# The second expert 12 and 14 slots behind the first layer in place of 13 and 15

**Trace summary.** How to read it: one execution, slowest core, us unless ns; L and a number is a source line. 1 busy time by engine, 2 the same in 40 slices (tenths; PEclk the granted TensorE clock), 3 DMA queues, 4 the chain that set the end, 5 groups by cost and what they waited for, 6 DMA issues and landing times.

```text
span 1191.8 us, 16208 instructions
## 1 busy us (share of the span) xinstructions
PE 1175.8 (99%) x4658; PEld 812.0 (68%) x4658; DVE 1072.0 (90%) x1126; ACT 1079.1 (91%) x1323; POOL 635.2 (53%) x490
## 2 busy tenths in 40 slices
PE   8999999999999999999999999999999999999998
PEld 3776666667667676666766767667676767667665
DVE  3799989999999999999999999999999999999940
ACT  4599989999999999999999999999999999999963
POOL 0121456556646656555665565565566565556565
PEclk9989999999999999999999999999999999999999
DMA  9830024545445444445445445454454554454440
GB/s 372 312 96 9 1 67 100 125 116 133 116 120 128 124 116 123 115 124 129 122 113 132 121 118 131 109 130 116 124 132 107 133 124 115 124 127 123 115 100 17
DMA packets 63043, 144.70 MB, mean 121 GB/s; under 512 B 7144, under 2 KB 47656, under 8 KB 61096
## 3 DMA queue, kind: packets, MB, share of 16 engines
q0 software_dynamic: 27072, 57.27, 27.3%
q1 hardware_dynamic: 35944, 87.09, 19.0%
HBM read 23.42 MB, written 6.39 MB: 25 GB/s over the span
## 4 chain that ended last, share of the span: by engine, by line
PE 77%; DVE 10%; issue 6%; ACT 4%; DMA 3%; DVEq 0%; ACTq 0%; SPq 0%; POOLq 0%
PE acc L616 23%; PE acc L546 8%; PE hid L588 6%; PE hid L590 6%; PE hid L589 6%; PE hid L522 6%; PE hid L523 6%; DVE work L917 3%; DVE work L885 3%; PE acc L559 3%; PE acc L555 3%; PE acc L554 3%; DVE work L899 3%; ACT work L699 1%; PE acc L441 1%
## 5 line engine op out<-in xcount | busy, mean ns | idle before, releaser
L961 POOL TENSOR_TENSOR work<-work 128x960 f32<-128x960 f32 x208 | 370.9, 1783 | 248.5 <-DVE work L917 108.2
L616 PE MATMUL acc<-work,wout_sb 128*128 128x480 f32 x832 | 368.3, 565 | 0.0
L885 DVE TENSOR_TENSOR work<-work,hid 128x960 f32<-128x960 f32 x208 | 238.7, 1148 | 32.6 <-ACT work L699 32.4
L899 DVE SCALAR_TENSOR_TENSOR work<-work,coef_den 128x960 f32<-128x960 f32 x208 | 260.2, 1251 | 0.0
L890 DVE SCALAR_TENSOR_TENSOR work<-work,coef,hid 128x960 f32<-128x960 f32 x208 | 252.5, 1214 | 6.5
L917 DVE SCALAR_TENSOR_TENSOR work<-work,coef 128x960 f32<-128x960 f32 x208 | 251.9, 1211 | 5.9 <-ACT work L732 4.2
L729 ACT ACTIVATE work<-hid 128x960 f32<-128x960 f32 x208 | 204.0, 981 | 33.0 <-PE hid L590 32.2
L616 PEld LDWEIGHTS acc<-work,wout_sb 128*128 128x128 f32 x832 | 157.1, 189 | 102.4 <-issue 89.0
L522 PE MATMUL hid<-q_att,aw_hi 113*128 113x480 f32 x416 | 224.0, 539 | 1.8 <-DVE work L890 1.7
L699 ACT ACTIVATE work<-hid,coef 128x960 f32<-128x960 f32 x208 | 225.3, 1083 | 0.0
L724 ACT ACTIVATE work<-work 128x960 f32<-128x960 f32 x208 | 211.2, 1015 | 2.2 <-DVE work L899 2.2
(11 more groups left out here) (126 smaller groups left out, 1291.0 us busy)
## 6 DMA issues: line engine op xcount, KB each, us to landing
g_lo<-work SPq DMA_DIRECT2D x141, 240.0 KB, 2.7
g_lo<-g_neg POOLq DMA_DIRECT2D x141, 240.0 KB, 3.2
pair_lo<-work SPq DMA_DIRECT2D x45, 480.0 KB, 2.8
pair_lo<-pair_neg POOLq DMA_DIRECT2D x45, 480.0 KB, 4.4
outT<-w_in_sb SPq DMA_DIRECT2D x26, 240.0 KB, 3.4
work<-v SPq DMA_DIRECT2D x6, 1024.0 KB, 8.3
work<-qT SPq DMA_DIRECT2D x12, 480.0 KB, 4.2
work<-kT SPq DMA_DIRECT2D x5, 1024.0 KB, 7.2
```

The lines of the kernel that those rows point to most:

```text
L616: mm = nc.tensor.matmul(acc2[:, 0:TILE], wout2_sb[:, 2 * po + c, :], rbuf[:, (j - LAG_OUT2) % R_BUFS, c, :], start=(po == 0 and c == 0), s ...
L885: nc.vector.tensor_tensor(u, u, h, ALU.mult).then_inc(v_ready, 1)
L899: nc.vector.scalar_tensor_tensor(out=q, in0=y, scalar=B_RATIO, in1=y, op0=ALU.add, op1=ALU.mult).then_inc(den1_ready, 1)
L961: nc.gpsimd.tensor_tensor(r, r, r, ALU.mult).then_inc(sq_ready, 1)
```

**Starting point.**

| what | value |
|---|---|
| time, median of 3 | 1194.66 us (1194.55 to 1196.75) |
| time of the profiled execution | 1193.8 us |
| its span | 1191.8 us |
| TensorE busy | 1175.8 us (99%) |
| VectorE busy | 1072.0 us (90%) |
| ScalarE busy | 1079.1 us (91%) |
| GpSimd busy | 635.2 us (53%) |
| mean granted TensorE clock | 0.996 |
| share of TensorE in the chain that ended last | 77% |

**Reference program.**

```python
def _attn_ref(q, k, v, agents):
    scale = 1.0 / np.sqrt(q.shape[-1])
    def sm(a, b):
        s = scale * (a @ b.transpose(0, 2, 1))
        s = s - s.max(-1, keepdims=True)
        e = np.exp(s)
        return e / (e.sum(-1, keepdims=True) + 1e-09)
    return (sm(q, agents) @ (sm(agents, k) @ v))

def _moe_ref(x, w_in, w_out, a, b):
    h = x @ w_in
    h2 = h * h
    P = a[0] + a[1] * h + a[2] * h2 + a[3] * h2 * h
    Q = 1.0 + np.abs(b[0]) * np.abs(h) + np.abs(b[1]) * h2
    return (P / (Q + 1e-6)) @ w_out

def _moe2_ref(x, w_in, w_out, s, b):
    r = np.maximum(x @ w_in, 0.0)
    return (s * (r * r) + b) @ w_out

out = _moe2_ref(_moe_ref(_attn_ref(q, k, v, agents)))   # weights left out
```

**Change tried.** The hidden layer of the second expert runs 12 slots behind the first layer, its square 13 (it follows as LAG_HID2 + 1) and its output sum 14. A tile's first hidden matmul of the second expert comes in place 4 of the slots in place of place 5, one slot behind the slot in which the first expert ends that tile. The column sums of the second weights move a slot earlier with it. There are 13 query score steps for 12 slots: steps_of gives slot 11 the last two. The loop has one slot less at its end.

```diff
--- before.py
+++ after.py
@@ -69,9 +69,9 @@
 
 LAG_OUT1 = 4
 LAG_NEG = 2
-LAG_HID2 = 13
+LAG_HID2 = 12
 LAG_SQ = LAG_HID2 + 1
-LAG_OUT2 = 15
+LAG_OUT2 = 14
 COLSUM_SLOT = LAG_HID2 - 8
 PLAIN = 20
 W1_SPLIT_SLOT = 3
@@ -99,7 +99,7 @@
 Q_SUM_SLOT = 3
 Q_TURN_SLOT = 6
 Q_STEPS = TILES // 2
-assert Q_STEPS <= LAG_HID2
+assert Q_STEPS <= LAG_HID2 + 1
```

**After the run.** The edit cost 6.5% of the run time.

| | before | after |
|---|---|---|
| time, median (lowest to highest) | 1194.92 us (1194.55 to 1196.75) | 1273.16 us (1270.74 to 1274.46) |
| span of the profiled execution | 1191.8 us | 1268.7 us |
| TensorE busy | 1175.8 us (99%) | 1191.8 us (94%) |
| mean granted TensorE clock | 0.996 | 0.985 |

The kernel became 78 us slower, a ratio of 1.0649 with a 95% interval of 1.063 to 1.0669. Most of the loss sits at one place of the tile, in 25 of the 26 tiles. The timeline of TensorE in the kernel after, for one tile (start us, length us, instruction, idle before and its releaser), answers to the earlier trace rows.

A forecast was written before the change was run, and what follows sets the result against it. The prediction took TensorE to bound the kernel, busy 949.13 of 950 us in the steady stretch. A stall of 2.45 us a tile, 64 us over 26 tiles, gave 1258 us, with a range of 1230 to 1277 us.

The forecast's parts named there:

- TensorE would stall once a tile: Before the second expert's first hidden matmul, now place 4: x1_lo ready at 533.63, wanted at 530.56, 3.07 us late.
- a choice between 1.28 and 3.07 us: Stall per tile: 1.28 us if GpSimd's 1.79 us copy wait vanished, 3.07 us with nothing caught up; 2.45 us taken.
- ScalarE's Relu waits for the late hidden matmuls: Relu (L729), already waiting 33.0 us in all, stands ahead of the reciprocal, so ScalarE and VectorE are held too.
- the low end of the range (1228 us): All of GpSimd's 1.79 us copy wait goes away, leaving 1.28 us a tile, 33 us over 26 tiles.
- VectorE did catch up a little: VectorE, busy 909.39 of 950 us, can catch up a little, so the DMA copy would come a little sooner.
- its upper end: Nothing caught up: 26 tiles at 3.07 us of stall, 80 us, 1274 us; the range went to 1277 us.
- a microsecond or two for the slot saved at the loop's end: Loop ends one slot sooner, but its matmuls move into the full body: worth a microsecond or two at most.
- The ways to the other side: Outcomes other than a slowdown: chance 0.03 for faster by over 0.2%, 0.04 for within 0.2%.
- The forecast's strongest one: Slack makes the whole chain to x1_lo over 3 us earlier; no stall left, about 1193 us; no separate chance given.

**Why the prediction was right, and which term it left out.**

**The cause was named rightly.** The forecast said that TensorE would stall once a tile in front of the second expert's first hidden matmul, because GpSimd makes x1_lo (the low part of the first expert's sum, which that matmul reads) only behind its wait for a DMA copy, its own DMA and q_divide (the division of the query weights). That is the main cause of the measured loss: TensorE waited 63.4 us for x1_lo where it had waited 1.2 us before. With x1_lo made ahead of those three and the new lags kept, the stall is gone and the kernel takes 1189.7 us, in place of 1273.2 us with x1_lo in its old position and 1196.1 us for the kernel before. With x1_lo ahead of q_divide alone it takes 1238.2 us and the wait is 39.0 us. The 78 us are then, by estimate, about 68 us of stall (63.4 us idle and 0.17 us more at each of 25 stalls), 14 to 15 us of TensorE's clock behind the stalls, and 3.5 us that the shorter lag gives back.

**The size of the stall came from two rows of the trace before.** x1_lo ended 3.07 us behind the point at which TensorE would now want it. Measured were some 2.5 us of idle time in most tiles (2.53 us in the tile shown), or 2.70 us from start to start. The forecast took 2.45 us, a choice between 1.28 and 3.07 us that no row fixed, and 64 us in all; 25 stalls came to 63.4 us of idle time. That the two agree so closely is luck in part.

**The other engines catch up little, as was argued.** The forecast said that ScalarE's Relu waits for the late hidden matmuls and holds ScalarE and VectorE as well, so that the phases stay nearly as they are. ScalarE's idle time there grew from 33.0 to 101.8 us. GpSimd's wait for the copy in front of x1_lo was 1.79 us before and 1.83 us after: none of it went away, which was the way to the low end of the range (1228 us). The little that was caught up lies further ahead. From TensorE's start of place 3 (the slot in which the tile's last pair is summed) to the end of x1_lo there were 10.87 us before (522.76 to 533.63) and 10.38 us after (601.50 to 611.88), 0.5 us less. GpSimd's square, which waits for VectorE, already starts 0.56 us sooner behind the same point (4.42 us before, 3.86 us after). So VectorE did catch up a little, as the forecast said, but the wait for the copy did not shrink by it.

**The term left out is TensorE's clock.** The forecast of 1258 us was 15 us low. The sum had the stall alone, and so took the matmuls behind it to run as fast as ever. They do not: behind 9 of the 25 stalls the granted clock of the next 5 us was 0.66 to 0.68, that is 1.2 GHz for two thirds of it, against 1.00 behind the others. Those tiles took about 1.7 us longer, about 15 us in all. With the stall filled by 11 matmuls the mean clock went from 0.985 back to 0.996 and the kernel took 1263.3 us in place of 1273.2 us, with the stall still there. So at least some 10 us of the 78 are the clock; the fill itself costs 2.4 us at the last tile, where nothing is left to wait for. The rest of the miss is two smaller terms: each stall costs 2.70 us from start to start where its idle row says 2.53, so that 25 of them cost about 68 us in place of 64, and the shorter lag gave back 3.5 us. 4 + 14 to 15 - 3.5 us is the 15 us of the miss. The Trainium skill's page "TensorE: Matmul & The Clock Gate", Part 1, says that the array's clock is gated to half by default and that activity releases it; the trace agrees that activity matters, with the clock at 0.66 behind some stalls and 1.00 where the stall was filled. Why it fell behind some stalls and not behind others of the same length, no run here shows.

**The range held because its upper end took no catching up.** 26 x 3.07 us gave 1274 us, and the range went to 1277 us. That it held 1273.2 us is luck in part: two errors cancel there, for the stall is shorter than 3.07 us, and the clock, of which the forecast says nothing, adds about what it lacks.

**The gain of the shorter lag was undersized.** The forecast allowed a microsecond or two for the slot saved at the loop's end. With x1_lo early in both kernels the lags of 12 and 14 take 1189.7 us and those of 13 and 15 take 1193.2 us, 3.5 us apart. Of these, 3.1 us lie behind the last first-layer matmul: from it to TensorE's end there are 48.8 us with the short lags and 51.9 us with the old ones. The matmuls that moved forward cost nothing in the body, where the forecast had given TensorE no room for them.

**The ways to the other side did not occur.** The forecast's strongest one was that the slack makes the chain to x1_lo over 3 us earlier. It became 0.5 us earlier. The rival tested in the experiments was that one slot less between the layers costs time in other waits too: with x1_lo early the kernel is 6 us faster than before, so no such cost is left, two query score steps in one slot included.

**What to carry to other kernels.**

Before a stage is moved a slot nearer to its input, find in the trace when that input's last producer ends and when the consumer would start: the difference, times the tiles, is most of the answer. Then look at what stands ahead of the producer on its engine: here a 1.4 us instruction stood behind a wait for a copy that it does not need, and moving it ahead of that wait turned a loss of 78 us into a gain of 6 us. To a stall of TensorE that comes once a tile add what its clock may lose behind it; here that was about a fifth of the stall (14 to 15 us on 68).

**What was unexpected of the hardware.**

- Stalls of one length had two consequences: idle times of 2.53 us (at 612.01) and 2.53 us (at 793.52) were followed by 5 us at a granted clock of 1.00 and of 0.66. It was the low one behind 9 of 25. What decides between the two is open.
- 24.4 us less waiting for x1_lo brought 10.0 us less busy time of TensorE with it, for the same matmuls, and only 2 stalls of 23 with the low clock behind them.
- Filling the stalls with 286 matmuls more made the kernel 10 us faster.
